# Reading a two-column head mask from SBUF instead of from PSUM

## What was changed

The copies of the mask in PSUM, and the function that names them, are taken out. The multiply into `rhead` reads the mask from `own` in SBUF: columns 0 and 48 of its 96 columns, for 96 partitions. The output `rhead` and the per-partition scalar `rlast` were in SBUF before and remain there. The counts of the semaphore of constants fall by two, and TensorE's wait for the two copies goes.

```diff
-        def head_mask(r, i):
-
-            b_tr = bank[5] if is_first(r) and i % 2 else bank[0]
-            return b_tr[0:W2, 3 * P:3 * P + 2]
...
-            sp.wait_ge(consts_v, 6)
+            sp.wait_ge(consts_v, 4)
...
             pe.wait_ge(consts_g, 3)
             keep_warm(WARM[0])
-            pe.wait_ge(consts_v, 2)
...
-                    act.wait_ge(consts_v, 5)
+                    act.wait_ge(consts_v, 3)
...
             dve.wait_ge(consts_g, 5)
-            for i in range(2):
-                nc.vector.tensor_copy(head_mask(0, i), own[0:W2, 0:W2:D]).then_inc(consts_v, 1)
...
-            dve.wait_ge(consts_v, 5)
+            dve.wait_ge(consts_v, 3)
...
                 dve.wait_ge(rlast_ready, G + 1)
-                nc.vector.tensor_scalar(rhead[0:W2, i % 4, :], head_mask(r, i), rlast[0:W2, i % 4:i % 4 + 1], None,
+                nc.vector.tensor_scalar(rhead[0:W2, i % 4, :], own[0:W2, 0:W2:D], rlast[0:W2, i % 4:i % 4 + 1], None,
                                         ALU.mult).then_inc(rhead_ready, 1)
```

## The program it belongs to

```python
# attention, per batch and head
for t in range(S):
    state = alpha[:, :, t, :, None] * state + einsum('bhd,bhe->bhde', k[:, :, t], v[:, :, t])
    y[:, :, t] = einsum('bhd,bhde->bhe', q[:, :, t], state)
# x = y as (B, S, H*D)
# mixer
h = maximum(xt @ w_tok1, 0) @ w_tok2           # over positions, 768 -> 256 -> 768
u = x + h.transpose(0, 2, 1)
x = u + maximum(u @ w_ch1, 0) @ w_ch2          # 384 -> 1536 -> 384
# gated channel mix, with each position blended with the one before it
k = maximum(xk @ w_k, 0)
out = sigmoid(xr @ w_r) * ((k * k) @ w_v)      # 384 -> 1024 -> 384
```

## Where the time went without the edit

| what | value |
|---|---|
| time, median of 3 runs | 725.35 us (725.28 to 725.4) |
| span of the profiled execution | 723.5 us |
| TensorE busy | 718.9 us (99%) |
| VectorE busy | 473.0 us (65%) |
| ScalarE busy | 325.4 us (45%) |
| GpSimd busy | 200.3 us (28%) |
| L1319 multiply into `rhead`, 96x2 (VectorE), 96 times | median 215 ns |
| L1316 reciprocal into `rlast`, 96x1 (VectorE), 96 times | median 132 ns, mean 133 ns |
| L1334 `qs_lo` (VectorE), 144 times | min 336, median 344, max 2035 ns |

### One profiled run, no edit

The page is one execution under the profiler, slowest core; times in us unless marked ns, Lnnn a source line. Parts: engine busy times, 40 slices in busy tenths (PEclk is TensorE's granted clock), DMA queues, the critical chain, the costliest instruction groups (busy, mean ns, idle before and its releaser), DMA issues.

```text
span 723.5 us, 12712 instructions
## 1 busy us (share of the span) xinstructions
PE 718.9 (99%) x4230; PEld 676.7 (94%) x4230; DVE 473.0 (65%) x1245; ACT 325.4 (45%) x899; POOL 200.3 (28%) x354
## 2 busy tenths in 40 slices
PE   9999999999999999999999999999999999999998
PEld 7999999999999999999999999998888888888898
DVE  7988888875988875888884412347474655647361
ACT  6876544433544442544443331337353543527160
POOL 4876564333343332334432440210000000000000
PEclk9999999999999999999999999999999999999999
DMA  9965535542435544343531323012120111120201
GB/s 204 234 149 92 85 58 113 77 70 68 54 45 84 103 81 72 56 57 57 112 63 25 97 88 121 34 44 77 23 61 19 30 54 34 45 44 1 44 0 44
DMA packets 240751, 50.99 MB, mean 70 GB/s; under 512 B 221936, under 2 KB 237872, under 8 KB 240688
## 3 DMA queue, kind: packets, MB, share of 16 engines
q1 hardware_dynamic: 236368, 44.86, 32.9%
q0 software_dynamic: 1280, 4.72, 1.8%
q10 hardware_dynamic: 3040, 0.61, 0.5%
HBM read 37.17 MB, written 12.98 MB: 69 GB/s over the span
## 4 chain that ended last, share of the span: by engine, by line
PE 98%; DVE 1%; issue 0%; ACT 0%; POOL 0%; DVEq 0%; POOLq 0%
PE bank L889 21%; PE bank L905 21%; PE bank L971 14%; PE bank L993 11%; PE bank L801 5%; PE bank L980 4%; PE bank L769 4%; PE bank L877 4%; PE bank L842 3%; PE bank L1015 2%; PE bank L806 2%; PE bank L799 2%; PE bank L764 1%; PE bank L726 1%; PE bank L858 1%; PE bank L1002 1%
## 5 line engine op out<-in xcount | busy, mean ns | idle before, releaser
L1135 ACT ACTIVATE hid_hi<-bank 128x384 fp32r<-128x384 f32 x96 | 47.2, 492 | 117.5 <-PE bank L889 117.4
L1424 DVE SCALAR_TENSOR_TENSOR hid_lo<-bank,hid_hi 128x384 fp32r<-128x384 f32 x96 | 53.3, 555 | 68.2 <-ACT hid_hi L1135 67.3
L889 PE MATMUL bank<-u_hi,wch_hi 128*128 128x384 f32 x288 | 72.0, 357 | 0.0
L889 PE MATMUL bank<-u_lo,wch_hi 128*128 128x384 f32 x288 | 65.9, 336 | 0.0
L905 PE MATMUL bank<-hid_lo,wch_hi 128*128 128x384 f32 x288 | 65.6, 335 | 0.0
L889 PE MATMUL bank<-u_hi,wch_lo 128*128 128x384 f32 x288 | 65.6, 335 | 0.0
L905 PE MATMUL bank<-hid_hi,wch_hi 128*128 128x384 f32 x288 | 65.4, 334 | 0.0
L905 PE MATMUL bank<-hid_hi,wch_lo 128*128 128x384 f32 x288 | 65.4, 334 | 0.0
L633 POOL TENSOR_SCALAR_AFFINE_SELECT relu_k<-relu_k 128x256 f32<-128x256 f32 x72 | 29.3, 407 | 111.3 <-ACT relu_k L1117 111.3
L1100 ACT ACTIVATE x_hi<-bank 128x96 fp32r<-128x96 f32 x96 | 23.5, 245 | 78.3 <-PE bank L806 65.4
L1334 DVE SCALAR_TENSOR_TENSOR qs_lo<-qkd,rhead,qs_hi 96x128 fp32r<-96x128 f32 x144 | 50.8, 392 | 10.3 <-ACT qs_hi L1129 8.9
(11 more groups left out here) (202 smaller groups left out, 1741.2 us busy)
## 6 DMA issues: line engine op xcount, KB each, us to landing
w_raw<-in_moe_w_ch SPq DMA_DIRECT2D x12, 384.0 KB, 3.5
vt<-in_v SPq DMA_DIRECT2D x48, 72.0 KB, 2.3
x_scratch<-x_sum SPq DMA_DIRECT2D x18, 192.0 KB, 2.1
x_sum<-x_scratch SPq DMA_DIRECT2D x72, 48.0 KB, 2.2
out<-x_half SPq DMA_DIRECT2D x40, 64.0 KB, 1.9
qka_words<-in_alpha SPq DMA_DIRECT2D x49, 48.0 KB, 2.2
qka_words<-in_k SPq DMA_DIRECT2D x49, 48.0 KB, 2.3
qka_words<-in_q SPq DMA_DIRECT2D x49, 48.0 KB, 2.3
```

Of the source, the lines that this page charges most:

```text
L889: mm = nc.tensor.matmul(dst, ch1_w(a, n % KC, jj), u[c][:, n % KC, half * HT:(half + 1) * HT], start=(n == 0), stop=(n == 3 * KC - 1))
L1135: nc.scalar.activation(dst, b_ring[t % 2][:, 0:HT], func).then_inc(tile_hi, 1)
L1424: ins = nc.vector.scalar_tensor_tensor(dst, src, 0.0, hi, ALU.max, ALU.subtract)
```

## Forecast, written ahead of the run

The prediction took VectorE and TensorE as level in the head, and TensorE as full in later batches. Ten split waits of 0.9 us made 9 us, discounted to 6 us, giving 731 us, between 724.4 and 737.

## Timing with the edit

Slower: a run takes 2.2% more time than it did.

The changed kernel took 743.13 us (median of 4 runs, 738.31 to 751.38) against 725.32 us: ratio 1.0225, 95% interval 1.0194 to 1.0256. It is 18 us slower. Its runs differ much more than those of the kernel before (725.14 to 725.40), and each is the slower the lower its mean granted clock: 738.31 us at 0.998, 743.10 and 743.17 us at 0.984, 751.38 us at 0.968. The profile after is of the last of these, which the ratio leaves out as it leaves out every run more than 1.5% above the fastest of its kernel; a profile of the same loss near full clock comes with the fifth experiment.

What follows compares the result with a forecast made beforehand.

Steps and rivals of the forecast that it cites:

- The direction and the mechanism: 96x2 multiply, all in SBUF, may wait for GpSimd as one qs_lo did; slower by over 0.2%, chance 0.60.
- Where it counts: Most of the effect before 50 us, in batch 0's attention steps, where VectorE and TensorE are level.
- ten splits times half a split, 9 us, discounted to 6 us: In the head, ten GpSimd splits of 1.82 us each meet one multiply: 10 x 0.9 = 9 us, taken as 6.
- The half: In the head, a multiply meeting a GpSimd split waits half a split on average, 0.9 us.
- The discount: In the head's wait estimate, 9 us is cut to 6 us because collisions in qs_lo are rare.
- The sum: The head's multiply waits behind GpSimd splits, 10 x 0.9 = 9 us, discounted to 6 us.
- The side term: The multiply does not wait and its shorter SBUF read leaves 724.8 us; faster by over 0.2%, chance 0.08.

Runs made afterwards that it cites:

- the fifth experiment: The kernel before with the mask read from SBUF in batch 0 only, from PSUM in batches 1 to 3: 742.37 us against 725.24 us, ratio 1.0220.
- the one-column run: The changed kernel with its 96x2 multiply cut into two multiplies of one column each: 727.10 us against 725.26 us, ratio 1.0025.
- run 94: Not a run number: in the one-column run, 94 of 192 multiplies start beside a two-tensor GpSimd operation; that run took 727.10 us.

## Looking back

### Why the prediction was right in its mechanism and wrong in its size

**The main cause.** With its mask in SBUF, the two-column multiply on VectorE does not run beside GpSimd's two-tensor operations. In the changed kernel's profile 37 of the 96 multiplies start while such an operation is under way, and all 37 end after it: 35 within 0.04 us of its end, two at the end of the operation behind it. Of the 47 multiplies that start so in the kernel before, with the mask in PSUM, none takes over 0.22 us. In the attention steps of batch 0 the multiply meets eight of GpSimd's splits of weights, 1.8 us each, almost from their start and stands still until each ends. At full clock that is most of the loss: the changed kernel's best run, at a mean clock of 0.998, is 13.0 us slower than before. The idle time that it gives TensorE also brings the granted clock down, in three of the four runs to a mean of 0.984 or less, which makes the rest, or more.

Three runs show that it is this exclusion. With `own` still read from SBUF, but as one of two tensors with the other in PSUM, the kernel took 725.17 us and no multiply was over 214 ns. With the multiply cut into two one-column multiplies, all in SBUF, it took 727.10 us and none was over 211 ns. With the splits cut into quarters the waits behind them shrank from 1.76 to 0.55 us, and the time was 729.71 us.

**The direction and the mechanism were right.** The forecast was 731 us (724.4 to 737) against 743.13 us measured. It said slower, because one `qs_lo` operation (VectorE's low part of the scaled q, with all its tensors in SBUF) had taken 2.04 us instead of 0.34 us beside GpSimd, and the new multiply might wait in the same way. It does wait: 1.76 us beside a split of 1.81 us, ending 0.02 us after it. The Trainium skill, "SBUF — State Buffer", section "Who interferes with whom", says that a tensor_scalar in a two-port mode and GpSimd shut each other out for a whole instruction. The traces agree: nearly always the wait is the rest of the GpSimd operation in flight. The Trainium skill, "VectorE: DVE Perf Modes", section "What auto-detection actually checks", ties the two-port mode to a single source and a destination that are both in SBUF. The runs agree as far as waits can show a mode: with the single source in PSUM, or with a second tensor that lies in PSUM, no multiply waits. A lone column does not wait either; that is the one-column run's finding and not the page's.

**Where it counts was right.** The forecast put most of the effect into the first 50 us, where VectorE and TensorE are level. With the mask from SBUF in batch 0 alone the kernel took 742.37 us, with it in batches 1 to 3 alone 725.88 us. In the later batches the waits are real: in the changed kernel's profile VectorE was busy 276.8 us in them (76.7 to 412.0 us), where it had been busy 265.9 us. But TensorE has queued work to go on with, and was busy 334.9 of those 335.3 us.

**The step that failed: ten splits times half a split, 9 us, discounted to 6 us.** The half assumed that a multiply falls anywhere within a split. The discount assumed that the multiply collides as rarely as `qs_lo`. Near full clock eight multiplies waited, each 1.76 us instead of 0.23: 8 x 1.53 = 12.2 us, twice the 6.

The half was wrong because both operations are paced by the same step: ScalarE's part of the split runs at a fixed place in it, and so GpSimd starts eight of the ten splits just ahead of a multiply. The profile of the kernel before shows that already, outside the rows that the forecast was worked out from (timeline: start us, us):

```profile
36.48 0.51 ACT L1057 ACTIVATE wch_hi<-w_raw 128x384 fp32r<-128x384 f32 x1
...
37.06 1.82 POOL L583 TENSOR_TENSOR wch_lo<-w_raw,wch_hi 128x768 fp32r<-128x768 f32 x1 [0.47 <-ACT wch_hi L1057]
37.13 0.21 DVE L1319 TENSOR_SCALAR rhead<-bank,rlast 96x2 f32<-96x2 f32 x1
...
40.76 1.82 POOL L583 TENSOR_TENSOR wch_lo<-w_raw,wch_hi 128x768 fp32r<-128x768 f32 x1 [0.48 <-ACT wch_hi L1057]
40.82 0.21 DVE L1319 TENSOR_SCALAR rhead<-bank,rlast 96x2 f32<-96x2 f32 x1
```

ScalarE's part ends at 36.99 us, the split starts at 37.06 and the multiply at 37.13. Split and multiply start 0.06 to 0.07 us apart, every second step, and waits do not break the lock, because they delay both: two steps that took 3.69 us (40.82 - 37.13) took 5.21 us.

The discount was wrong because `qs_lo` was no measure of how often the multiply waits. In the kernel before, 70 of its 144 operations start while a two-tensor operation of GpSimd is under way, and only 10 of them take over 0.40 us; of the changed kernel's multiplies that start so, all wait. `qs_lo` has two tensors to read besides its scalar, the multiply has one.

**The term that was missing: TensorE's clock.** The sum took a wait to cost its own length. At full clock it does. In the profile with the mask from SBUF in batch 0 alone the clock is 1.00 until 58 us, and the last multiply of that batch starts at 58.84 us where it started at 46.32 us, 12.5 us later. But behind each wait TensorE idles, and from 58 to 69 us its granted clock is 0.50. The rest of the head, up to the first `qs_hi`, then takes 9.5 us (58.84 to 68.3) where it took 5.3 (46.32 to 51.6): 4.2 us more, and with the 12.5 us nearly the whole 17.1 us by which that span is longer. A single delay of 1.9 us in the old kernel, at one step and with nothing else changed, cost 3.7 us in its best run and 23 us in its worst, whose clock stayed at half from 23 to 67 us.

Clock and waits do not simply add in the changed kernel. In its profile the clock falls at 22 us already, TensorE becomes the limit of the steps, and the waits of the head come to 7.4 us only. With batch 0 alone changed the best run, 737.64 us at a mean clock of 0.995, lost 12.4 us, hardly more than the 12.2 us of the waits alone. Time above 725.3 us, beside what the clock alone would take by (1 - clock) x span:

| run of the changed kernel | mean clock | over before | clock's part |
|---|---|---|---|
| 738.31 us | 0.998 | 13.0 us | 1.5 us |
| 743.17 us | 0.984 | 17.9 us | 11.9 us |
| 751.38 us | 0.968 | 26.1 us | 24.0 us |

**The side term was wrong and small.** The multiply from SBUF was thought to come near the reciprocal's 133 ns, which would have left 724.8 us. It takes 226 ns without a wait, 215 ns from PSUM.

Two things stay open. No run here tells why the clock falls in one run and not in another after the same delay. And no run tells whether the second tensor or its place in PSUM is what lets the two-tensor multiply run beside GpSimd: `qs_lo`, two tensors and all in SBUF, waits only sometimes.

### What to carry to other kernels

Before moving an operand of a small VectorE operation from PSUM to SBUF, ask whether the operation then has one tensor source with everything in SBUF, and look at what GpSimd runs beside it: the wait is what is left of the GpSimd operation, up to 1.5 us here, and does not follow from the multiply's own 0.23 us. A two-tensor operation with everything in SBUF is not safe either, only less often held (`qs_lo` took up to 2.04 us instead of 0.34). Don't take the average over a random phase where both engines are paced by the same step; read from the timeline which starts first and by how much. Where TensorE is level with the engine that is delayed, price its clock too: a delay of 1.9 us cost 3.7 to 23 us here, though waits of up to 1.2 us cost 0.6 us in all, no more than the noise, in the batches where TensorE has other work queued.

### What the runs showed of the hardware

- Two columns on 96 partitions are enough for the exclusion (longest multiply 1773 ns). One column is not: in the one-column run 94 of 192 multiplies start beside a two-tensor operation of GpSimd, and the longest took 211 ns.
- A waiting multiply ends 0.02 to 0.04 us after the GpSimd operation. It can wait out a second one: in the changed kernel two multiplies that met an operation of 0.4 us waited out the next one as well, 1.17 and 1.21 us in all.
- One delay of 1.86 us on VectorE was followed in one run by a granted clock of 0.50 for some 44 us, with TensorE busy 43.00 of 43.00 us from 23 to 66 us. In four other runs the mean clock was 0.995 or more.
- The reciprocal into `rlast`, also from SBUF to SBUF but with one column, never waited: 132 ns in the median and 152 ns at most in the changed kernel, 132 and 159 ns before it.
